# First weights folded by the parity of their rows ahead of the second stage, and data folded a second time about column 64

### Which function is being tuned?

```python
X = np.fft.fft(x, axis=1)                 # x: (2, 3008, 256)
X = np.fft.fft(X, axis=2).real            # -> 6016 rows of 256
h = X @ w_in                              # (256, 2048)
g = np.where(h >= 1, h, np.where(h <= -1, 0.0, (h + 1) ** 2 / 4))
y = g @ w_out                             # (2048, 256)
h2 = y @ w_in2
return np.maximum(0.01 * h2, h2) @ w_out2
```

### What does the change do?

A column transform of 256 points repeats itself by the parity of its rows: columns k and 128 - k of the cosine matrix agree in even rows and differ in sign in odd rows. The weights are now loaded with even and odd rows apart, each parity takes one product with one 128 x 128 matrix, and 8 products fold all weights where 16 did. The data are folded once more to fit: sums and differences about column 128 (`ab`), then sums and differences of those about column 64 (`zf`). VectorE makes `ab` and the sums, GpSimd the differences (`z_minus`), ScalarE the edge columns in two copies.

ScalarE moves each quarter out of PSUM in five copies, written over the raw weights in SBUF. VectorE then makes the high parts from SBUF (`fold_high`), GpSimd the low parts (`fold_low`). All four quarters are multiplied ahead of the second stage. Three are copied out ahead of it too; the last is copied after the first x1 parts. The loads and stores of the alternating sums move with it, and the weights' fourth quarter is loaded earlier.

```diff
--- before.py
+++ after.py
...
 FB = FF // P
-CW = 2 * P + 1
+CW = P + 1
 XCUT = 64
...
 W2_SLOT = {15: 0, 17: 1, 20: 2, 22: 3, 24: 4, 26: 5, 28: 6, 30: 7}
-FOLD_SLOT = {1: (2, 0), 2: (2, 1), 4: (3, 0), 6: (3, 1)}
+FOLD_SLOT = {1: 2, 3: 3}
 WO_SLOT = {2: 0, 5: 1, 9: 2, 13: 3}
...
         zf = [sb(f"zf{q}", [P, 2, D], F32) for q in range(2)]
+        ab = [sb(f"ab{q}", [P, 2, 2, P], F32) for q in range(2)]
         tw = [sb(f"tw{q}", [P, 2, P], F32) for q in range(2)]
         xe_hi, xe_lo = sb("xe_hi", [P, PAIRS], F32R), sb("xe_lo", [P, PAIRS], F32R)
         xo_hi, xo_lo = sb("xo_hi", [P, PAIRS], F32R), sb("xo_lo", [P, PAIRS], F32R)
         xm = sb("xm", [P, PAIRS], F32)
-        r_row = sb("r_row", [1, PAIRS], F32)
+        r_row = sb("r_row", [P, PAIRS], F32)
         half = sb("half", [P, 1], F32)
         NB = 2 * R2
         early = ExitStack()
-        c_raw, f_raw, m_row = sb("c_raw", [P, 2, CW], F32), sb("f_raw", [P, P], F32), sb("m_row", [1, 2, 512], F32)
+        c_raw, f_raw, m_row = sb("c_raw", [P, 2, CW], F32), sb("f_raw", [P, P], F32), sb("m_row", [P, 2, 512], F32)
         x_raw = [sb(f"x_raw{i}", [P, CH, D], F32, early) for i in range(6)]
...
-        p_fold = [[p_se, p_so], [p_eo, p_h2]]
-        odd_mask = c_raw[:, 0, 2 * P:CW]
+        p_fold = [[p_se, p_so], [p_eo, p_h2], p_y1, p_y2]
+        odd_mask = c_raw[:, 0, P:CW]
         def folded(t, kind):
-            return p_fold[t == 1][kind][:].rearrange("q (p i) -> q i p", i=4)
+            return p_fold[t][kind][:].rearrange("q (p i) -> q i p", i=4)
         def quarter(w, t):
             return w[:, t * 512:(t + 1) * 512].rearrange("q (i p) -> q i p", i=4)
+        def part(w, t):
+            return w[:, t * 512:(t + 1) * 512]
+
         so_im = p_so[:].rearrange("p (g c) -> p g c", c=P)[:, :, 0:R1]
-        so_re = p_so[:].rearrange("p (g c) -> p g c", c=P)[0:1, :, R1:P]
+        so_re = p_so[:].rearrange("p (g c) -> p g c", c=P)[R1:R1 + 1, :, R1:P]
...
                 store_first(c)
+            load_wi(3)
+            store_m(0)
             sp.wait_ge(first_out, 16 * NCH)
             for q in range(2):
                 load_z(q, q, 0)
-            store_m(0)
+            store_m(1)
             store_stage1(0)
             store_stage1(1)
             load_m(0)
+            load_m(1)
             load_wo(0)
-            store_m(1)
             store_stage1(2)
-            load_wi(3)
-            load_m(1)
+            store_m(2)
             load_x(NCH)
             store_stage1(3)
             load_x(NCH + 1)
             store_stage1(4)
+            load_m(2)
             load_wo(1)
...
             def slot(g, j, bt):
-                if FOLD_SLOT.get(g - 2, (0, 0))[1] == 1:
-                    store_m(FOLD_SLOT[g - 2][0])
+                if g == 2:
+                    store_m(3)
                 if g == 5:
                     for b in range(NCH):
                         sp.wait_ge(s1_out[b], 16)
                 c = batch1_chunk(g, 5)
                 if c is not None:
                     store_stage1(c)
-                if FOLD_SLOT.get(g - 3, (0, 0))[1] == 1:
-                    load_m(FOLD_SLOT[g - 3][0])
+                if g == 6:
+                    load_m(3)
                 if 6 <= g < 10:
...
                     m = 2 * (g // FB + 1) + q + 2 * j
-                    sp.wait_ge(z_fold, m - 1)
-                    sp.wait_ge(z_edge, m - 1)
+                    sp.wait_ge(z_sum, m - 1)
                     load_z(m, q, g // FB + 1 + j)
...
+            def fold_low(t):
+                pool.wait_ge(fold_hi, t + 1)
+                for kind, hi, lo in ((0, w1e_hi, w1e_lo), (1, w1o_hi, w1o_lo)):
+                    last = nc.gpsimd.tensor_tensor(part(lo, t), part(wi_raw[:, kind, :], t), f32(part(hi, t)),
+                                                   ALU.subtract)
+                last.then_inc(fold_lo, 1)
+
+            def z_minus(m, q, tile):
+                pool.wait_ge(z_sum, m + 1)
+                if tile > 0:
+                    pool.wait_ge(st2_done, m - 1)
+                out4 = zf[q][:].rearrange("p g (h c) -> p g h c", h=2)
+                nc.gpsimd.tensor_tensor(out4[:, :, ::-1, R1 + 1:P], ab[q][:, :, :, 1:R1], ab[q][:, :, :, P - 1:R1:-1],
+                                        ALU.subtract).then_inc(z_diff, 1)
+
+            fold_low(0)
+            for q in range(2):
+                z_minus(q, q, 0)
+            fold_low(1)
+
             def split_wo(t):
...
                     split_wo(WO_SLOT[g])
+                if g - 1 in FOLD_SLOT:
+                    fold_low(FOLD_SLOT[g - 1])
                 if 0 <= l2 < UNITS - FB:
                     if l < UNITS:
                         pool.wait_ge(g1_lo_done, l + 1 + FB * j)
                     split_g2(l2, j)
+                if half_tile(g, 7, 10) is not None:
+                    q = half_tile(g, 7, 10)
+                    z_minus(2 * (g // FB + 1) + q + 2 * j, q, g // FB + 1 + j)
                 for part in range(2):
...
                     pe.wait_ge(s1_copied, c)
+                    pe.wait_ge(fold_raw, QUARTERS)
                 elif c > 1:
...
-            def fold_w(t, kind):
-                if t == 0 and kind == 0:
+            def fold_w(t):
+                if t == 0:
                     pe.wait_ge(c_in, 16)
-                if kind == 0:
-                    pe.wait_ge(wi_in[t], 16)
-                if t == 2 and kind == 0:
-                    pe.wait_ge(x1_lo_done, 1)
-                    pe.wait_ge(xm_in, 16)
-                elif t == 3:
-                    pe.wait_ge(fold_lo, 5 + kind)
-                cols = slice(kind * P, (kind + 1) * P)
+                pe.wait_ge(wi_in[t], 16)
+                if t > 1:
+                    pe.wait_ge(s1_copied, NCH + t - 3)
                 for k in range(2):
-                    last = mm(p_fold[t == 1][kind][:], c_raw[:, k, cols], wi_raw[:, k, t * 512:(t + 1) * 512],
-                              start=(k == 0), stop=(k == 1))
-                last.then_inc(fold_done, 1)
+                    mm(p_fold[t][k][:], c_raw[:, k, 0:P], wi_raw[:, k, t * 512:(t + 1) * 512], start=True,
+                       stop=True).then_inc(fold_done, 1)
...
                 stage1(c)
-            for t in range(2):
-                for kind in range(2):
-                    fold_w(t, kind)
+            for t in range(QUARTERS):
+                fold_w(t)
             def stage2(m, q, tile, first):
                 pe.wait_ge(t_in[q], 16 * (tile + 1))
                 pe.wait_ge(z_fold, m + 1)
+                pe.wait_ge(z_diff, m + 1)
                 pe.wait_ge(z_edge, m + 1)
                 if q == 0 and not first:
                     pe.wait_ge(x1_hi_done, 2 * tile)
                     pe.wait_ge(x1_lo_done, 2 * tile)
                     if tile == 1:
-                        pe.wait_ge(fold_lo, 2 * QUARTERS)
                         pe.wait_ge(xm_in, 16)
                     else:
                         pe.wait_ge(r_done, tile - 1)
                 elif q == 0:
-                    pe.wait_ge(fold_lo, 2)
+                    pe.wait_ge(fold_raw, 1)
                 for bt in range(2):
...
             stage2(1, 1, 0, True)
+            pe.wait_ge(fold_raw, 3)
             for grp in range(GROUPS):
                 q, bt = grp // 2, grp % 2
                 last = mm(p_y1[0][:, grp * R1:(grp + 1) * R1],
-                          zf[q][:, bt, P:P + 1].to_broadcast([P, P]), tw[q][:, bt, R1:P], start=True, stop=True)
+                          zf[q][:, bt, P + R1:P + R1 + 1].to_broadcast([P, P]), tw[q][:, bt, R1:P], start=True, stop=True)
             last.then_inc(xm_done, 1)
...
                     if g < FB and f % 4 == 0:
-                        pe.wait_ge(fold_lo, max(f // 2 + 2, 4))
+                        pe.wait_ge(fold_lo, f // 4 + 1)
+                    if g == 0:
+                        pe.wait_ge(fold_raw, 2)
                     cf = slice(f * P, (f + 1) * P)
...
                         stage1(batch1_chunk(g, 3))
-                    if g in FOLD_SLOT:
-                        fold_w(*FOLD_SLOT[g])
                     sum1(g, j)
...
             def edge(m, q, tile):
-                act.wait_ge(z_in[q], 16 * (tile + 1))
+                act.wait_ge(z_sum, m + 1)
                 if not (tile == 0):
                     act.wait_ge(st2_done, m - 1)
-                nc.scalar.copy(zf[q][:, :, 0:D:P], z[q][:, :, 0:D:P]).then_inc(z_edge, 1)
+                nc.scalar.copy(zf[q][:, :, 0:P:R1], ab[q][:, :, :, 0])
+                nc.scalar.copy(zf[q][:, :, P:D:R1], ab[q][:, :, ::-1, R1]).then_inc(z_edge, 1)
...
-            def fold_out(t, kind):
-                act.wait_ge(fold_done, 2 * t + kind + 1)
-                if kind == 0:
-                    nc.scalar.copy(quarter(w1e_hi, t), folded(t, 0)).then_inc(fold_hi, 1)
-                else:
-                    nc.scalar.mul(quarter(w1o_hi, t), folded(t, 1), odd_mask).then_inc(fold_hi, 1)
-                    if t > 1:
```

(88 more changed lines are left out.)

### What does the profiler show before the change?

One profiled execution on the slowest core, in us unless ns is written; L12 is line 12 of the kernel. 1 busy time (PEld: TensorE's weight loads), 2 busy tenths in 40 slices (PEclk: granted clock), 3 DMA queues, 4 the chain that ended last, 5 costly groups with the idle time before them and its releaser, 6 DMA issues.

```text
span 1005.3 us, 16115 instructions
## 1 busy us (share of the span) xinstructions
PE 997.5 (99%) x6022; PEld 879.1 (87%) x6022; DVE 623.6 (62%) x1099; ACT 614.1 (61%) x1112; POOL 266.5 (27%) x204
## 2 busy tenths in 40 slices
PE   9999999999999999999999999999999999999998
PEld 4677888888898898888888889889889888989998
DVE  1888666666656666665666666665666666566532
ACT  4778666556656656655655655665665665565554
POOL 1123553222222222222222222222222222223220
PEclk9999999999999999999999999999999999999999
DMA  8883110100200100200100010010020010010000
GB/s 230 259 248 110 58 43 7 53 1 6 53 1 7 53 2 6 53 1 1 40 20 1 6 54 1 6 53 2 6 53 1 6 54 1 1 27 1 1 22 17
DMA packets 25260, 39.27 MB, mean 39 GB/s; under 512 B 3439, under 2 KB 16634, under 8 KB 25182
## 3 DMA queue, kind: packets, MB, share of 16 engines
q1 hardware_dynamic: 25182, 38.25, 13.3%
HBM read 25.76 MB, written 12.47 MB: 38 GB/s over the span
## 4 chain that ended last, share of the span: by engine, by line
PE 96%; DVE 1%; DMA 1%; ACT 1%; issue 0%; SPq 0%; ACTq 0%; DVEq 0%
PE p_h L464 25%; PE p_y2a L464 14%; PE p_y2b L464 14%; PE p_eo L464 13%; PE p_y1a L464 13%; PE p_y1b L464 13%; PE p_se L464 1%; PE p_so L464 1%; DVE h L949 1%; DMA alternating_sums<-m_row 1%; DMA x_raw<-x 0%; DMA stage_scratch<-wraw 0%; DVE g_lo L888 0%; DVE e_full L924 0%; DVE h L895 0%
## 5 line engine op out<-in xcount | busy, mean ns | idle before, releaser
L426 POOL TENSOR_TENSOR g_lo<-g,g_hi 128x512 fp32r<-128x512 f32 x176 | 228.6, 1299 | 623.9 <-DVE g_lo L888 621.1
L771 ACT ACTIVATE g<-p_h 128x512 f32<-128x512 f32 (+1 forms) x184 | 109.6, 596 | 329.7 <-PE p_h L464 329.7
L924 DVE SCALAR_TENSOR_TENSOR e_full<-xm,w1m,p_eo 128x256 f32<-128x256 f32 x183 | 87.8, 480 | 314.9 <-PE p_eo L464 314.8
L949 DVE SCALAR_TENSOR_TENSOR h<-a,h 128x512 f32<-128x512 f32 (+1 forms) x192 | 236.6, 1232 | 0.3 <-ACT a L763 0.3
L464 PE MATMUL p_h<-y_hi,wi_hi 128*128 128x512 f32 (+1 forms) x368 | 144.3, 392 | 0.8 <-ACT y_hi L786 0.8
L464 PE MATMUL p_h<-y_hi,wi_lo 128*128 128x512 f32 (+1 forms) x368 | 144.0, 391 | 0.0
L464 PE MATMUL p_h<-y_lo,wi_hi 128*128 128x512 f32 (+1 forms) x368 | 142.2, 392 | 0.0
L757 ACT ACTIVATE a<-h,half 128x512 f32<-128x512 f32 (+1 forms) x192 | 136.9, 713 | 3.1 <-DVE h L895 3.1
L888 DVE TENSOR_TENSOR g_lo<-h,g_hi 128x512 fp32r<-128x512 f32 (+1 forms) x192 | 132.8, 692 | 6.0 <-ACT g_hi L749 4.4
L778 ACT CAST g_hi<-g 128x512 fp32r<-128x512 f32 (+1 forms) x192 | 117.6, 612 | 5.4
L763 ACT ACTIVATE a<-a 128x512 f32<-128x512 f32 (+1 forms) x192 | 119.1, 620 | 0.0
(11 more groups left out here) (126 smaller groups left out, 2058.1 us busy)
## 6 DMA issues: line engine op xcount, KB each, us to landing
z<-stage_scratch SPq DMA_DIRECT2D x24, 256.0 KB, 3.6
out<-y_out SPq DMA_DIRECT2D x42, 128.0 KB, 2.3
x_raw<-x SPq DMA_DIRECT2D x16, 256.0 KB, 5.2
tw<-twid SPq DMA_DIRECT2D x24, 128.0 KB, 3.5
stage_scratch<-s SPq DMA_DIRECT2D x8, 384.0 KB, 3.9
wi_raw<-w_in SPq DMA_DIRECT2D x4, 512.0 KB, 8.1
wo_raw<-w_out SPq DMA_DIRECT2D x4, 512.0 KB, 6.8
wraw<-w_in SPq DMA_DIRECT2D x4, 512.0 KB, 4.7
```

What stands on the lines that cost most here:

```text
L426: nc.gpsimd.tensor_tensor(g2_lo[l2 % 2][:, 0:w], g2[l2 % 2][:, 0:w], f32(g2_hi[l2 % 2][:, 0:w]), ALU.subtract).then_inc(g2_lo_done, 1)
L771: nc.scalar.activation(g2[n2 % 2][:, 0:w], h2_bank(n2)[:, 0:w], ACT.Prelu, alpha=0.01).then_inc(g2_done, 1)
L924: nc.vector.scalar_tensor_tensor(e_full[n % 2][:], xm[:], w1m[:, f:f + 1], eo_bank(n)[:, 0:PAIRS], ALU.mult, ALU.add).then_inc(e_done, 1)
L949: nc.vector.scalar_tensor_tensor(h1[m % 4][:, 0:w], a1[m % 2][:, 0:w], 1.0, h1[m % 4][:, 0:w], ALU.min, ALU.max).then_inc(g1_done, 1)
```

### How long did it take before?

| | |
|---|---|
| median of 3 runs | 1006.83 us (1006.32 to 1008.92) |
| profiled execution, its own time / its span | 1007.11 / 1005.3 us |
| PE, DVE, ACT, POOL busy over the span | 997.5, 623.6, 614.1, 266.5 us |
| granted TensorE clock | 1.00 |
| 31 to 36 us: PE, DVE, ACT, POOL busy | 5.00, 4.39, 2.56, 0.00 us |
| 36 to 41 us | 4.64, 4.85, 4.66, 2.39 us |
| 41 to 46 us | 5.00, 4.97, 4.68, 0.29 us |
| 46 to 51 us | 5.00, 4.51, 4.13, 2.09 us |
| 56 to 61 us | 5.00, 3.58, 4.63, 1.60 us |
| 66 to 71 us | 5.00, 3.60, 4.30, 0.00 us |
| 81 to 86 us | 5.00, 4.90, 5.00, 2.25 us |
| 101 to 111 us (10 us) | 10.00, 6.22, 6.73, 5.60 us |

### What did the forecast say?

VectorE was taken to set the end: -5 + 2.2 + 2.5 + 0.7 - 0.9 = -0.5 us, against -4.4 + 2.2 = -2.2 us by TensorE alone. Called about -1 us with rounding, this gave 1005.8 us, range 1002.3 to 1009.3.

### Did it help?

New time over old: 1.0085, so slower.

| | before | changed |
|---|---|---|
| median | 1007.11 us | 1016.25 us (1014.94 to 1016.38) |
| ratio | | 1.0085, 95% interval 1.0068 to 1.0103 |
| span of the profiled execution | 1005.3 us | 1014.3 us |
| its mean granted TensorE clock | 1.00 | 0.993 |

The change made the kernel slower by 9.1 us. The loss is over before the second layer starts. In the chain of waits the first product of the second layer begins at 91.42 us before and at 100.18 us in the changed kernel, 8.8 us later, and from there on the two run alike.

A forecast was written before the change was run, and what follows sets the result against it.

The forecast's parts named there:

- four calls of the weight fold go from the slots: First slots: two calls on the chain of waits go, worth 3.4 us; x's wait perhaps 1 us earlier; up to -4.4 us.
- ScalarE's copies end at 29.4 us and the second stage starts near 30.5 us: Ahead of the second stage: ScalarE's copies for three quarters, some 7.7 us from 21.7 us, delay TensorE's start by 2.2 us.
- a late start was priced as its own length: Start of the second stage on TensorE: moved from 28.33 to near 30.5 us, counted as +2.2 us.
- GpSimd blocks VectorE for 2.5 us: Early slots: four more GpSimd subtractions of about 1.3 us each newly block VectorE for 2.5 us.
- the replacement of PSUM reads by SBUF copies: On VectorE: its old low parts, 2.9 us, become copies of about 2 us, counted as -0.9 us.
- VectorE's 5 us of idle time between 31 and 70 us pay for it: On VectorE, 31 to 70 us: some 5 us of its idle time is used up, counted as -5 us.
- 0.7 us for the data fold: On VectorE: each extra fold operation of two data folds costs 0.33 us, together 0.7 us.
- The rival, ScalarE's last quarter holding up the first slots at 1010.5 us,: First slots: ScalarE's last quarter makes VectorE's idle time unusable, about 1010.5 us; no own chance, slower overall 0.18.
- The sum itself: First 91 us: -2.2 us by TensorE alone, -0.5 us by VectorE, which sets the end at about -1 us.

### Why was the prediction wrong?

The prediction was 1005.8 us with a range of 1002.3 to 1009.3; the time was 1016.25 us against 1007.11, slower by 9.1 us. The main cause is the idle time that the change puts on TensorE just ahead of the second stage, with the lower clock that follows it, and beside it GpSimd's new subtractions, which block VectorE. With TensorE merely kept busy there by products that nothing reads, the kernel took 1012.16 us, 4.1 us less. With GpSimd's low parts of the last two weight quarters left out as well, it took 1008.35 us, another 3.8 us less. That is 0.8 us more than the kernel before in the same round (1007.51 us). By the first product of the second layer in the traces, the 8.8 us of the loss are 4.5 for the first, 3.2 for the second and 1.1 us that are left.

With both held off, the gain of the change can be seen: from the first product of the first slot to the first-stage product of slot 3 the kernel took 1.8 us less than before, and from there to slot 12 another 1.5 us less. But the second stage still began 3.0 us later and with the products for xm took 0.2 us more, and the stretch from slot 12 to the second layer took 1.2 us more.

- **Predicted: four calls of the weight fold go from the slots, worth up to 4.4 us.** The products did go: the changed kernel's chain has no fold call behind 31 us, where each had cost 1.72 us. With TensorE kept busy and the low parts left out, the stretches that had held them came 3.3 us shorter, as said above. In the changed kernel only the first part was kept, 1.2 us up to slot 3: from the first-stage product of slot 3 to slot 12 the kernel before needs 31.3 us, 3.4 of them for two fold calls; the changed one needs 34.4 us without them.
- **Predicted: ScalarE's copies end at 29.4 us and the second stage starts near 30.5 us.** Right in kind, too small. The fifteen copies took 9.0 us, from 22.00 to 31.01 us, as each took the full 0.58 to 0.68 us with hardly any overlap, where 7.7 us were reckoned from copies that overlapped. The start was 31.56 us, +3.2 us instead of +2.2. Nor is ScalarE all of it, as the sum had it: with five of the copies moved behind the second stage, it still began at 30.64 us and waited for GpSimd's differences of the data fold, for which the prediction had no term at that place.
- **The step that failed first: a late start was priced as its own length.** TensorE had nothing to do for 2.96 us, where it had waited 0.85 us before. The granted clock then fell to 0.50 (1.2 GHz), and stayed there from 31 to 41 us. The second stage with the xm products took 5.1 us instead of 2.7. A second fall, from 51.2 to 54.6 us, made two first-stage products take 2.9 us instead of 1.7. The prediction has no term for it. Keeping TensorE busy gave back 4.1 us.
- **Predicted: GpSimd blocks VectorE for 2.5 us.** Right in kind, too small: 3.8 us by the medians of the two kernels with TensorE kept busy, 3.2 us by their traces. Four VectorE operations that began during GpSimd's new subtractions took 1.78, 1.50, 0.80 and 1.76 us instead of 0.68, 0.42, 0.68 and 0.68: 3.4 us more in slots 3 to 5. The Trainium skill, "SBUF — State Buffer", section "SBUF: two separate sides", says that of a GpSimd operation and a VectorE operation that has two SBUF inputs or runs in a two-port mode, the one that starts first keeps their common ports for its whole instruction; the durations of the operations with two SBUF inputs agree with it. The cast has one SBUF input only and was blocked too; that fits if it runs in a two-port mode, which no run here shows. The prediction took the replacement of PSUM reads by SBUF copies as a small gain, -0.9 us. But the operations with an input in PSUM kept their 0.42 us inside a GpSimd operation, and the cast from SBUF took 1.50 us.
- **Predicted: VectorE's 5 us of idle time between 31 and 70 us pay for it.** This failed. Between 31 and 36 us VectorE was busy for 1.03 us instead of 4.39, waiting for a second stage at half clock; between 41 and 61 us it was busy for 19.8 of 20 us. Idle time was spent ahead of the work and was not there when it came.
- **Predicted: 0.7 us for the data fold.** Too small, and not only VectorE's. With the data fold's instructions alone added to the kernel before, it took 1013.65 us, 6.1 us more: TensorE was idle for 2.2 us ahead of the second stage, the clock fell there too, and a copy of ScalarE that now waits for VectorE held a first-stage product back for 1.2 us. The fall of the clock there is the same kind of loss as the changed kernel's first one; how much of the 6.1 us would add to the 4.1 us was not measured. From slot 12 to the second layer this kernel took 0.75 us more than before, the changed one 1.2 us more: so the data fold alone shows 0.75 us of that, and the rest is open.
- **The rival, ScalarE's last quarter holding up the first slots at 1010.5 us,** was not it. ScalarE ends that quarter at 38.95 us and then stands idle for 0.80 us until VectorE's h is there. It does become true when a second quarter is moved behind the second stage: 1015.48 us, only 0.8 us less, with TensorE waiting 2.5 us for w_out.
- **The sum itself:** it gives -0.5 us by VectorE, the slower of its two paths, and was called about -1 us. The difference is small beside the 9.1 us.

The 4.1 and 3.8 us depend on the order in which they are taken. With the low parts left out first, the kernel took 1009.42 us, and keeping TensorE busy was then worth 1.1 us; in the profiled execution without the low parts the first lower clock lasted 3.4 instead of 10 us. That VectorE's delay helps to bring on the second fall of the clock is likely, since TensorE was idle for 1.8 us just before it, waiting for a g_lo that stood behind blocked operations. It isn't shown: with the same idle time of 1.8 us, but TensorE kept busy ahead of the second stage, the clock did not fall. Also open is why the first fall lasted so differently.

### What carries over to other kernels?

Work taken off the busiest engine is only worth what the others can deliver into the gap, so first find the engine whose chain ends at the next start: here fifteen copies of 0.6 us stood ahead of a stage that had waited 0.85 us. Price a wait of a few us on TensorE with the clock behind it, and test that price on the chip with products that nothing reads; here seven of them gave back 4.1 us. And where VectorE sets the pace, count a GpSimd operation on SBUF as time taken from those VectorE operations that have all their inputs in SBUF; here four subtractions cost 3.2 to 3.8 us.

### What was not expected of the hardware?

- TensorE's clock fell to 0.50 behind 2.96 us of idle time, behind 2.7 us without the low parts, and also behind 2.2 us in three other kernels; 0.85 us in the kernel before left it at 1.00. The time spent at 0.50 after the first fall was anything from 3.4 to 10 us, with TensorE busy nearly throughout.
- A copy of 64 or even of 1 partition by 512 from PSUM took ScalarE 0.58 us, like one of 96 partitions by 512, 0.58 us. Two whole ones back to back began 0.48 us apart; the fifteen parts in a row took 0.60 us each on average. Five copies of parts cost at least as much as five whole ones.
- GpSimd's subtraction is lengthened as well: 1.26 to 1.27 us for one, 1.73 to 1.77 us where VectorE works on SBUF alone. The one that ran from 48.63 us beside VectorE operations with an input in PSUM took 1.27 us, and they took their usual 0.42 us.
